# First weight's high halves made by ScalarE behind steps 9 to 12, its low halves by GpSimd behind the queries of steps 12, 13, 15 and 17

**Trace summary.** The page is one execution under the profiler, slowest core; times in us unless marked ns, Lnnn a source line. Parts: engine busy times, 40 slices in busy tenths (PEclk is TensorE's granted clock), DMA queues, the critical chain, the costliest instruction groups (busy, mean ns, idle before and its releaser), DMA issues.

```text
span 709.9 us, 9952 instructions
## 1 busy us (share of the span) xinstructions
PE 675.9 (95%) x4032; PEld 566.2 (80%) x4032; DVE 309.4 (44%) x496; ACT 217.6 (31%) x394; POOL 134.4 (19%) x115
## 2 busy tenths in 40 slices
PE   5967499999999999999999999999999999999998
PEld 4755478888888888898888888888888888888897
DVE  5623257606417146128743444335333453343443
ACT  2322245515315235232222422224222242222322
POOL 3333413322403312819900000000000000000000
PEclk9978789999999999999999999999999999999999
DMA  8994012000000001014100100001000010000100
GB/s 333 404 406 157 1 61 90 1 0 1 1 0 1 1 0 60 1 53 155 60 1 0 60 0 0 0 0 59 0 0 0 0 59 0 0 0 0 59 1 30
DMA packets 21633, 36.54 MB, mean 51 GB/s; under 512 B 1761, under 2 KB 10977, under 8 KB 21601
## 3 DMA queue, kind: packets, MB, share of 16 engines
q1 hardware_dynamic: 21168, 35.73, 13.7%
q10 hardware_dynamic: 432, 0.36, 0.2%
HBM read 31.36 MB, written 4.72 MB: 51 GB/s over the span
## 4 chain that ended last, share of the span: by engine, by line
PE 90%; ACT 3%; POOL 2%; DVE 2%; DMA 1%; issue 1%; SPq 0%; ACTq 0%; POOLq 0%
PE psum L887 28%; PE psum L874 27%; PE psum L826 14%; PE psum L795 11%; PE psum L733 3%; PE psum L769 3%; PE psum L747 2%; PE psum L808 1%; PE psum L763 1%; POOL win L375 1%; DMA qk<-qk 1%; ACT lnT L497 1%; POOL qk L371 1%; DVE solu L644 1%; ACT junk L486 1%
## 5 line engine op out<-in xcount | busy, mean ns | idle before, releaser
L874 PE MATMUL psum<-ys,w 128*128 128x512 f32 (+1 forms) x960 | 208.4, 368 | 0.0
L887 PE MATMUL psum<-w,gs 128*128 128x512 f32 x864 | 207.8, 390 | 0.1
L874 PEld LDWEIGHTS psum<-ys,w 128*128 128x128 f32 x960 | 169.0, 188 | 31.0
L887 PEld LDWEIGHTS psum<-w,gs 128*128 128x128 f32 x864 | 161.3, 188 | 33.5 <-DVE gs L688 0.7
L684 DVE SCALAR_TENSOR_TENSOR gate<-ramp 128x512 f32<-128x512 f32 (+1 forms) x80 | 57.4, 718 | 166.7 <-ACT ramp L531 166.7
L795 PE MATMUL psum<-win,xs 128*128 128x512 f32 x432 | 103.1, 393 | 0.0
L795 PEld LDWEIGHTS psum<-win,xs 128*128 128x128 f32 x432 | 79.9, 188 | 16.0
L826 PE MATMUL psum<-lnT,wout 128*128 128x512 f32 x384 | 88.7, 391 | 0.7 <-DVE lnT L652 0.7
L531 ACT ACTIVATE ramp<-psum 128x512 f32<-128x512 f32 (+1 forms) x80 | 44.3, 554 | 144.8 <-PE psum L874 144.8
L539 ACT ACTIVATE gs<-gate 128x512 fp32r<-128x512 f32 (+1 forms) x80 | 47.1, 589 | 125.5 <-DVE gate L686 125.5
L826 PEld LDWEIGHTS psum<-lnT,wout 128*128 128x128 f32 x384 | 71.6, 188 | 17.0 <-issue 2.3
(11 more groups left out here) (59 smaller groups left out, 432.5 us busy)
## 6 DMA issues: line engine op xcount, KB each, us to landing
kv<-kv SPq DMA_DIRECT2D x16, 512.0 KB, 13.9
qk<-qk SPq DMA_DIRECT2D x15, 512.0 KB, 13.6
out<-stage SPq DMA_DIRECT2D x18, 256.0 KB, 2.0
w_raw<-w_in SPq DMA_DIRECT2D x16, 256.0 KB, 2.8
w_raw<-w_out SPq DMA_DIRECT2D x16, 256.0 KB, 3.0
win_raw<-w_in SPq DMA_DIRECT2D x4, 512.0 KB, 15.9
wout_raw<-w_out SPq DMA_DIRECT2D x4, 512.0 KB, 14.0
qk_tail<-qk SPq DMA_DIRECT2D x4, 256.0 KB, 14.0
```

Of the source, the lines that this page charges most:

```text
L874: last = pe.matmul(ps_a[f % 4][:, 0:wide], w[:, a, k * P:(k + 1) * P], ys[:, x, k, 0:wide], start=(k == 0 and (a, x) == (0, 0)), stop=(k = ...
L887: last = pe.matmul(ps_o[t][:], gs[:, c % GS, x, t * P:(t + 1) * P], w[:, a, :], start=(c == 0 and (x, a) == (0, 0)), stop=(c == K2 - 1 and ...
```

**Starting point.**

| what | value |
|---|---|
| median of 3 runs | 712.33 us (711.15 to 713.17) |
| the profiled execution's own time | 712.13 us |
| its span | 709.9 us |
| PE busy | 675.9 us, 95% of the span |
| DVE, ACT, POOL busy | 309.4, 217.6, 134.4 us |
| steps of the attention, up to the first matmul of the first feed-forward | to 98.03 us |
| ScalarE, high half of one slice (L449), 4 of them | 1.05 us each, first starts 42.6 us, last 85.0 us |
| GpSimd, low half of one slice (L375), 4 of them | 2.34 us each, first starts 43.7 us, last 86.1 us |
| GpSimd, decay of one tile's queries (L371) | 1.23 us |

**Task.**

```python
# q, k, v: (4, 8, 576, 64) float32
scores = np.matmul(q, k.transpose(0, 1, 3, 2)) / np.sqrt(64)
gamma = 1.0 - 2.0 ** (-5.0 - np.arange(8))
rel = pos[:, None] - pos[None, :]
Dmat = np.where(rel >= 0, gamma[:, None, None] ** rel, 0.0)
attn = np.matmul(scores * Dmat, v)
x = attn.transpose(0, 2, 1, 3).reshape(2304, 512)

h = x @ w_in                                   # first feed-forward, 512 -> 1024
sm = softmax(h); solu = h * sm
x = layer_norm(solu) * g_ln @ w_out            # 1024 -> 512

h = x @ w_in2                                  # second feed-forward, 512 -> 2048
g = np.where(h >= 1, h, np.where(h <= -1, 0.0, (h + 1) ** 2 / 4))
out = g @ w_out2                               # 2048 -> 512
```

**Change tried.** The four high halves now stand, on ScalarE, at the end of steps 9, 10, 11 and 12, and the four low halves, on GpSimd, behind the query decays of steps 12, 13, 15 and 17. Before, both stood in steps 10, 12, 15 and 17. The operations themselves, their order and their number are as they were.

```diff
-        WIN_AT = ((2, 0), (2, 2), (3, 0), (3, 2))
+        WIN_HI_AT, WIN_LO_AT = ((1, 4), (2, 0), (2, 1), (2, 2)), ((2, 2), (2, 3), (3, 0), (3, 2))
...
             for b in range(BATCH):
                 for t in range(NT):
                     decayed(b, t)
-                    if (b, t) in WIN_AT:
-                        lo_win(WIN_AT.index((b, t)))
+                    if (b, t) in WIN_LO_AT:
+                        lo_win(WIN_LO_AT.index((b, t)))
...
                         keep_x(*divmod(step(b, t) - 1, NT))
-                    if (b, t) in WIN_AT:
-                        hi_win(WIN_AT.index((b, t)))
+                    if (b, t) in WIN_HI_AT:
+                        hi_win(WIN_HI_AT.index((b, t)))
```

**Predicted.** The prediction took TensorE's query waits to hold up attention and TensorE to bound the feed-forwards. Removing 20.7 us of stops and about 7 us of clock, 27.6 us together, from 712.3 us gave 684.7 us, range 681.5 to 690.

**After the run.** The edit saved 2.9% of the run time.

| | time, median | against the kernel before |
|---|---|---|
| before | 712.17 us (4 runs, 711.15 to 713.17) | |
| after | 691.05 us (4 runs, 690.72 to 692.18) | ratio 0.9706, 95% interval 0.9688 to 0.9724 |

The kernel is 21.1 us faster. That is the direction that was forecast, but 6.4 us short of the forecast 684.7 us and 1.05 us above the top of its range. The span of the profiled execution fell from 709.9 to 688.8 us, also by 21.1 us.

A forecast was written before the change was run, and what follows sets the result against it.

The forecast's parts named there:

- TensorE stood 20.7 us for them in four stops: Attention steps: GpSimd's waits for high halves, 34.0 us, delay the next tile's queries; TensorE's four waits, 20.7 us, go.
- The clock behind the stops: Attention score matmuls behind each stop: 16 take 2.08 us against 1.09 us before it; about 7 us to be gained.
- the steps from 10 on should keep the pace of batch 1: Attention from step 10: queries ready before wanted, so five steps take 15.5 us and step 20 comes at 69.4 us.
- The prediction's strongest way to a time no better than before: Attention: late query transfers keep TensorE waiting, feed-forward awaits last low half; near 715 us; chances 0.02 same, 0.01 slower.
- The feed-forwards only moved forward: Feed-forwards after attention: bound by TensorE, they only start earlier, by 27.6 us.
- the forecast's 70.4 us: Start of the first feed-forward: 3.1 us after the last step's scores at 67.3 us, where it was 98.03 us.

**Why the prediction had the direction right and the size wrong.**

**The main cause of the gain: GpSimd no longer waits for ScalarE's high half of `w_in`.** The prediction said that GpSimd stopped in front of each low half until ScalarE, behind the output copy of that same step, had made the high half; that the next queries came behind it; and that TensorE stood 20.7 us for them in four stops. This was right. In the changed kernel both waits are absent. With only the high halves moved earlier the kernel took 691.0 us, as much as with both moved (691.05 us), and TensorE's waits for queries fell from 20.7 to 1.9 us. (Both of these kernels also wait for the late transfer told below, so this does not price the low halves' move by itself.) With only the low halves moved it took 703.6 us, and two of the four stops were still there, 10.4 us together. What counts is that the high half is ready when GpSimd comes to it.

**The clock behind the stops: right in sum.** The prediction added some 7 us in all for the lower clock behind the stops. Once no long stop was left (the changed kernel with the tail values loaded early), the stretch from step 10's scores to the first feed-forward took 71.19 - 38.96 = 32.2 us against 59.7 us before, 27.4 us less, of which 20.7 us are the stops; the other 6.7 us are the clock and small waits, which no run separates. The granted clock was then 1.00 throughout, where the kernel before had 0.76 between 47 and 60 us; its 16 score matmuls took 2.08 us behind each stop and 1.09 us at full clock.

**The step that failed: "the steps from 10 on should keep the pace of batch 1".** By that pace, five steps in 15.5 us, the forecast put the first feed-forward 32.0 us behind the scores of step 10, which are the first of batch 2; it came 37.4 us behind them. The step was backed by counting the landings of queries, keys and values and GpSimd's work. One transfer was left out: the tail values of batches 2 and 3 (the values of their last 64 positions), 256 KB, loaded last because their buffer is in use until step 9's output. It was issued at 43.75 us and landed at 57.93 us, 14.2 us later; at 394 GB/s some 5.6 MB moved in that time, nearly all of it issued ahead of it. The kernel before used it at 64.55 us, so no wait for the transfer showed in its profile. But its trace had the conflict: the transfer landed near 56.8 us, and by the pace of batch 1 VectorE would want it at about 50.9 us (it is done with the masking of step 8 at 35.3 us; 15.5 us more for step 13, an estimate). Earlier by the stops that had gone, VectorE did want it at 51.8 us and waited 6.2 us. TensorE stood 5.4 us, and the granted clock between 60 and 68 us was 0.79.

That this is the missing 5.4 us of the stretch is shown from two sides. The changed kernel with that transfer issued early, into a buffer of its own, took 685.15 us, 5.9 us less than the changed kernel and 0.45 us above the forecast 684.7 us; its stretch took 32.2 us, against 32.0 by the forecast. The kernel before with the same edit took 711.8 us, ratio 0.9996 (0.9985 to 1.0008): the late transfer had cost it nothing. So the change exposed a wait that the old stops had hidden. About 1.3 us of the 5.4 us come from the decay of the tail values, which took 1.96 us beside a busy GpSimd instead of 0.68 us; with the transfer early the same operation took 2.66 us and TensorE, which still had work, stood no more than 0.13 us before the next scores.

**The prediction's strongest way to a time no better than before** was query transfers so late that TensorE waits as long as it did, and a last low half in the way of the feed-forward. Neither happened: GpSimd was busy for all of 47 to 60 us, yet the queries stayed ahead of TensorE, and the last low half ended at 59.4 us, 17 us before it was wanted. The prediction looked for lateness at the transfers that GpSimd waits for; the late one was VectorE's.

**The feed-forwards only moved forward: right.** 611.9 us before and 612.0 us after.

What stays open: step 10 began at 38.36 us in the kernel before and at 39.41 us in the changed kernel, though nothing differs in the program ahead of it. With the 5.4 us of the stretch, this makes the 6.4 us by which the first feed-forward came later than the forecast's 70.4 us. The rows show where it arises: the operations of step 1 ran slowly for longer after the change (its 16 score matmuls took 2.08 us instead of 1.65 us, its state update 1.05 us instead of 0.61 us), and step 2 began at 16.01 us instead of 14.10 us, though the profile gives the granted clock as 1.00 there in both kernels. With the tail values early it began at 15.50 us. Why the start differs from kernel to kernel, no run was made to explain.

**What to carry to other kernels.**

An operation that waits for another engine's product should stand in its engine's list well behind the place where the other engine makes it; otherwise everything behind it in the list waits too, here the queries of the next tile. One step was not enough here, because GpSimd runs ahead of the other engines: with only the high halves moved, a low half one step behind its high half still stopped GpSimd for 3.9 us, and with only the low halves moved one such stopped it for 2.95 us. With three to five steps between them, as in the change, no stop was left. When a stop is taken away, do not let the steady pace run on unchecked: go through every transfer that the stretch uses, on every engine, and compare its landing with the new time of its use. A transfer that no engine waits for in the profile before may have been covered by the very stop that goes.

**What the runs showed of the hardware.**

**A small transfer behind a full queue lands when the queue lets it.** The 256 KB of tail values took 14.2 us from issue to landing in the changed kernel, and 13.9 and 14.1 us where only one kind of half was moved. The 512 KB loads of queries on the same queue took hardly less, 13.6 us in the median. The stores of the output, 256 KB each on the same queue when it is nearly empty, took 2.0 us. The Trainium skill, DMA: Bandwidth & Descriptors, section Queues, rings and completion order, says that each DMA engine consumes the descriptors of a ring in ring order; the traces agree with a transfer that waits for what was issued ahead of it. Issued 12.6 us sooner, at 31.18 us, into a queue as full, the tail values took 14.1 us again and landed that much sooner: issue time set this landing.

**VectorE's operations with both inputs in SBUF grew long beside a busy GpSimd.** The decay multiply of 128 x 512 values took 0.68 us as a rule; in the changed kernel, where GpSimd ran without a pause from 47 to 60 us, it took as much as 2.24 us there, and 1.96 us for the tail values. GpSimd's 128 x 512 multiply went from 1.27 to up to 1.74 us. The masking beside them, which reads PSUM, stayed at 1.29 us for two. GpSimd's list of the changed kernel, around the tail values' multiply of 57.96 us:

```profile
57.03 2.34 POOL L375 TENSOR_TENSOR win<-win_raw,win 128x1024 fp32r<-128x1024 f32 x1
59.32 1.72 POOL L371 TENSOR_TENSOR qk<-qk,qdec 128x512 f32<-128x512 f32 x1
```

The low half ended at 59.37 us and the multiply at 59.92 us, 0.55 us later, a little less than the 0.68 us that it takes alone. The same multiply in three other kernels, with the tail values early, with only the high halves moved and with only the low halves moved:

```profile
51.46 2.66 DVE L589 TENSOR_TENSOR v_tail_b<-v_tail_b,tables 128x512 f32<-128x512 f32 x1
```

```profile
56.90 2.75 DVE L586 TENSOR_TENSOR v_tail<-v_tail,tables 128x512 f32<-128x512 f32 x1 [2.41 <-DMA v_tail<-v_tails]
```

```profile
56.84 0.69 DVE L586 TENSOR_TENSOR v_tail<-v_tail,tables 128x512 f32<-128x512 f32 x1 [5.30 <-DMA v_tail<-v_tails]
```

The first two began within 0.3 us of the start of a low half on GpSimd and ended 0.56 us after it (53.56 and 59.09 us); the third began while GpSimd stood idle, and took 0.69 us. The Trainium skill, SBUF — State Buffer, section SBUF: two separate sides, says that a VectorE operation with two SBUF inputs and a GpSimd operation that reads SBUF exclude one another on a shared port pair; these rows agree. It lengthened the late wait here by about 1.3 us (1.96 less 0.68), an estimate from the rows.
